# A fixed place for the first layer's weights, two raw places for each layer, and one tile loop on TensorE

## What was changed

Each layer has two raw slots. The first layer's weights of an expert are copied from the slot to `w1_now` before the expert's first tile in the loop: the first half of the columns by ScalarE, the second by GpSimd (tiles 0 and 1 still read slot 0). The second half of `w2_lo` is made by GpSimd, the first by VectorE. TensorE runs one loop over all tiles and always reads `w1_now`. The loads of the expert two further on start when the copy and the split have left the slot free. VectorE makes a longer table with flags and experts by tile. `T_HALF` is computed and not used.

```diff
-    WSLOT = 4
+    WSLOT = 2
...
-        w1s = [sb(f"w1_{i}", [P, DC, F]) for i in range(WSLOT - 1)]
+        w1all = sb("w1all", [P, WSLOT, DC, F])
+        w2all = sb("w2all", [P, WSLOT, FC, D])
...
+        w1_now = sb("w1_now", [P, DC, F])
+        w1s0 = w1all[:, 0, :, :]
...
             def replace(phase, e):
...
+                sp.wait_ge(p.w1_copied, free * 2)
+                sp.sem_inc(carried, 1)
+                sp.wait_ge(p.w1_tail, free * 2)
+                sp.sem_inc(carried, 1)
+                load_behind(x, w1_loaded, w1all, (w1, w1b), tiles)
...
+                sp.wait_ge(p.w2_split, free * 2)
+                sp.sem_inc(carried, 1)
+                sp.wait_ge(p.w2_tail, free * 2)
+                sp.sem_inc(carried, 1)
+                load_behind(x, w2_loaded, w2all, (w2, w2b), tiles)
...
+                def split_w2(t):
+
+                    first_tile, expert = flag_of(pool, phase, T_FIRST, t), expert_of(pool, phase, t)
+                    with pool.If(first_tile > 0):
+                        for n in range(2, 4):
+                            chunks = slice(2 * n, 2 * n + 2)
+                            pool.wait_ge(p.w2_hi_ready, t * 4 + (n + 1))
+                            carry()
+                            g.tensor_tensor(w2_lo[:, chunks, :].bitcast(f32r).unsqueeze(1), w2all[:, ds(expert & 1, 1), chunks, :],
+                                            w2_hi[:, chunks, :].unsqueeze(1), ALU.subtract).then_inc(p.w2_tail, 1)
+                    with pool.Else():
+                        pool.sem_inc(p.w2_tail, 2)
+
+                def copy_w1(t):
+
+                    begins, expert = flag_of(pool, phase, T_BEGIN, t), expert_of(pool, phase, t)
+                    with pool.If(begins > 0):
+                        pool.wait_ge(w1_loaded, weights_loaded(expert + E * phase))
+                        carry()
+                        pool.wait_ge(p.h_ready, t * 2)
+                        carry()
+                        for n in range(2, 4):
+                            g.tensor_copy(w1_piece(w1_now, n), w1all[:, ds(expert & 1, 1), :, n * (F // 4):(n + 1) * (F // 4)].rearrange("p s c f -> p (s c) f")
+                                          ).then_inc(p.w1_tail, 1)
+                    with pool.Else():
+                        pool.sem_inc(p.w1_tail, 2)
...
                     pool.wait_ge(p.loaded, 16 * (t - FIRSTS))
                     load_rows(first_rows[t - FIRSTS], slice(t % RING, t % RING + 1))
 
+                if phase:
+                    pool.wait_ge(p.table_ready, 1)
+                copy_w1(FIRSTS)
                 with pool.If(total > FIRSTS):
                     with pool.Fori(FIRSTS, total) as t:
                         take_row(t, xring[:, ds(t % RING, 1), kept])
                         pool.wait_ge(p.loaded, t * 16 + 16 * (RING - FIRSTS))
                         carry()
                         load_rows(row_of(t + RING), ds(t % RING, 1))
+                        split_w2(t)
+                        copy_w1(t + 1)
                         if phase == 0:
                             scatter_values(t)
...
+                        begin_values(t, first_tile, expert)
+                        relu(t, 0)
+                        if phase == 0:
+                            copy_yT(t)
                         copy_next(t, ds((t + 1) % RING, 1))
-                        relus(t)
-                        end_tile(t)
+                        if phase == 0:
+                            copy_lgT(t)
+                        relu(t, 1)
+                        copy_x(t + 2)
+                        begin_expert(t + 1)
+                        if phase == 0:
+                            router_exp(1, p.shifted, p.exps, t)
...
-                    pe.wait_ge(p.w2_split, t * 4 + 2 * (half + 1))
+                    pe.wait_ge((p.w2_split, p.w2_tail)[half], t * 2 + 2)
...
+                def tile(t):
+                    pe.wait_ge(p.x_copied, t + 1)
+                    carry()
+                    pe.wait_ge(p.w1_copied, t * 2 + 2)
+                    carry()
+                    first_layer(t, P)
...
-                with pe.Fori(0, E // WSLOT) as eo:
-                    for slot in range(WSLOT):
...
-                            with pe.Fori(0, n_e) as te:
-                                t = pe.snap(te + (both >> 5))
-                                pe.sem_inc(p.weights_here, 1)
-                                tile(t, slot)
+                total = pe.value_load(tab(phase, T_CUM, E), min_val=FIRSTS, max_val=NT)
+                with pe.If(total > FIRSTS):
+                    with pe.Fori(FIRSTS, total) as t:
+                        tile(t)
```

More of the change, by code:

```diff
@@ L59, in attention_moe_moe_kernel @@
     RING = 4
-    WSLOT = 4
+    WSLOT = 2
     assert REGION % P == 0
     assert LAST == DH == BLK and 2 * LAST == P and EXT[NI - 1] == S == 4 * P + LAST
-    assert B == WSLOT and NPAIR == DC == FC // 2
+    assert WSLOT == 2 and NPAIR == DC == FC // 2
     PAIRS, TOTAL = B * NPAIR, B * BSTEPS
@@ L128, in attention_moe_moe_kernel @@
         firsts = [[xring[:, 0, :], ys], [xs[1][:, 1, :], xs[1][:, 2, :]]]
-        past = y2T[:, 0:2, :].rearrange("p c (t e) -> p (c t) e", e=E)
+        past, odd = [y2T[:, c:c + 2, :].rearrange("p c (t e) -> p (c t) e", e=E) for c in (0, 2)]
         ident = sb("ident", [P, P])
@@ L164, in attention_moe_moe_kernel @@
         tile_no = sb("tile_no", [P, 2, 32])
-        tables = sb("tables", [P, 3 * 192])
-        tabf, *tabs = [tables[:, n * 192:(n + 1) * 192] for n in range(3)]
+        tables = sb("tables", [P, 3 * 256])
+        tabf, *tabs = [tables[:, n * 256:(n + 1) * 256] for n in range(3)]
         tabf = tabf.rearrange("p (r t) -> p r t", t=32)
@@ L231, in attention_moe_moe_kernel @@
         v_loaded = [sem(f"v_loaded{i}") for i in range(2)]
-        w1_loaded = [sem(f"w1_loaded{i}") for i in range(WSLOT)]
-        w2_loaded = [sem(f"w2_loaded{i}") for i in range(WSLOT)]
+        w1_first, w2_first = sem("w1_first"), sem("w2_first")
+        w1_loaded, w2_loaded = sem("w1_loaded"), sem("w2_loaded")
         first_hi_ready = sem("first_hi_ready")
@@ L297, in pad_ends, with weights_loaded, expert_of, flag_of @@
                 eng.dma_start(queues[phase][ds(row, P), :], pad[:, :]).then_inc(padded, 16)
[L299 to L306, removed]
+        def weights_loaded(x):
+            return x * LOAD + (FIRSTLOAD - LOAD)
+        def expert_of(eng, phase, t):
+            return eng.value_load(tabs[phase][0:1, T_EXPERT, ds(t, 1)], min_val=0, max_val=E)
+        def flag_of(eng, phase, row, t):
+            return eng.value_load(tabs[phase][0:1, row, ds(t, 1)], min_val=0, max_val=1)
+        def w1_piece(w, n):
+            return w[:, :, n * (F // 4):(n + 1) * (F // 4)]
         def heads_of(a, pair):
@@ L385, in _ @@
             load_firsts(0, NI * 16 * (B - 1))
[L387 to L394, removed]
-            def replace(phase, e):
[L398 to L417, removed]
@@ new lines, in load_behind, with load @@
+            def load_behind(x, loaded, to, sources, tiles):
+                def load():
+                    sp.dma_start(to[:, (x + WSLOT) % WSLOT, :, :], sources[(x + WSLOT) // E][(x + WSLOT) % E, :, :].rearrange("p (c n) -> p c n", n=to.shape[-1])
+                                 ).then_inc(loaded, 16)
+                if tiles is None:
+                    load()
+                else:
+                    with sp.If(tiles > 0):
+                        load()
+                    with sp.Else():
+                        sp.sem_inc(loaded, 16)
@@ new lines, in replace @@
+            def replace(phase, e):
+                p, x = ph[phase], E * phase + e
+                free = sp.value_load(tab(phase, T_CUM, T_FREE + e), min_val=FIRSTS, max_val=NT)
+                tiles = sp.value_load(tab(phase, T_N, e + WSLOT), min_val=0, max_val=NT) if e + WSLOT < E else None
+                sp.wait_ge(w1_loaded, weights_loaded(x + 1))
+                if e == 0:
+                    sp.wait_ge(w1_first, FIRSTLOAD)
+                    sp.wait_ge(p.h_ready, 2 * FIRSTS)
+                sp.wait_ge(p.w1_copied, free * 2)
[3 more added lines that the diff above has]
+                load_behind(x, w1_loaded, w1all, (w1, w1b), tiles)
+                sp.wait_ge(w2_loaded, weights_loaded(x + 1))
+                if e == 0:
+                    sp.wait_ge(w2_first, FIRSTLOAD)
+                sp.wait_ge(p.w2_split, free * 2)
[3 more added lines that the diff above has]
+                load_behind(x, w2_loaded, w2all, (w2, w2b), tiles)
@@ L426, in _ @@
                 sp.wait_ge(p.table_ready, 1)
[L427 to L434, removed]
                 if phase == 1:
@@ L438, in _ @@
                     replace(0, E - 1)
-                for e in range(E - 1 if phase == 0 else WSLOT):
+                for e in range(E - 1 if phase == 0 else E - WSLOT):
                     replace(phase, e)
@@ L442, in _ @@
```

(91 more changed lines are left out.)

127 lines of the change are left out of this document (52 added, 75 removed).

## What the kernel has to compute

```python
x = np.ascontiguousarray(attn_out.transpose(0, 2, 1, 3)).reshape(B * S, H * D)
# _moe_ref: tokens gathered by expert, at most `capacity` each
h = np.maximum(np.einsum('ecd,edf->ecf', disp, w1), 0.0)
y = np.einsum('ecf,efd->ecd', h, w2)
out[i] = gate_w[i] * y[expert_idx[i], pos[i]]
# _moe2_ref: only tokens with x @ w_skip > 0
h = np.maximum(xc[mask] @ w1[e], 0.0)
y[mask] = gate_w[mask, None] * (h @ w2[e])
out[do_compute] = xc + y
```

## Baseline

| what | before |
|---|---|
| time, median of 3 (lowest, highest) | 663.04 us (662.81, 664.57) |
| the profiled execution: time, span | 663.4 us, 661.8 us |
| TensorE busy | 642.2 us (97%) |
| VectorE, ScalarE, GpSimd busy | 370.6, 268.5, 214.9 us |
| granted TensorE clock | 0.994 |
| tile period, first stage (320 to 380 us) | 14.46 us |
| tile period at the step from the fourth to the fifth expert | 15.70 us |
| tile period, second stage (580 to 640 us) | 13.07 us |
| tile period, second stage, where an expert begins | 13.07 to 13.26 us |
| tiles on which an expert's `w2` is split in the loops | 5 in the first stage, 6 in the second |

### Its profile

One profiled execution on the slowest core, in us unless ns is written; L12 is line 12 of the kernel. 1 busy time (PEld: TensorE's weight loads), 2 busy tenths in 40 slices (PEclk: granted clock), 3 DMA queues, 4 the chain that ended last, 5 costly groups with the idle time before them and its releaser, 6 DMA issues.

```text
span 661.8 us, 16469 instructions
## 1 busy us (share of the span) xinstructions
PE 642.2 (97%) x5360; PEld 561.3 (85%) x5361; DVE 370.6 (56%) x1033; ACT 268.5 (41%) x657; POOL 214.9 (32%) x336
## 2 busy tenths in 40 slices
PE   7999999999999999999999999999999999999997
PEld 6788777777778888999888889987889998999996
DVE  4887998997887533377444366335611561411144
ACT  4676666666652122255221144224121542321142
POOL 6654457457340322232222223221212321121112
PEclk7999999999999999999999999999999999999999
DMA  7845747536321658113511078850482789411101
GB/s 245 216 160 169 263 152 225 185 122 198 113 75 52 173 182 311 33 39 105 222 32 32 32 285 323 348 222 35 149 326 66 301 327 370 160 48 48 32 18 35
DMA packets 30621, 106.38 MB, mean 161 GB/s; under 512 B 7214, under 2 KB 7726, under 8 KB 28017
## 3 DMA queue, kind: packets, MB, share of 16 engines
q1 hardware_dynamic: 20512, 81.55, 34.8%
q0 software_dynamic: 8912, 22.36, 10.2%
q10 hardware_dynamic: 1152, 1.87, 0.9%
HBM read 83.96 MB, written 28.63 MB: 170 GB/s over the span
## 4 chain that ended last, share of the span: by engine, by line
PE 82%; DVE 7%; DMA 4%; issue 3%; POOL 2%; ACT 1%; ACTq 0%; POOLq 0%; DVEq 0%
PE ps L1567 32%; PE ps L1575 25%; PE ps L1472 6%; PE ps L1416 5%; PE ps L1447 4%; PE ps L1479 3%; DVE negmax L827 2%; DMA rows<-queue 2%; PE ps L1539 2%; PE ps L1407 2%; PE ps L1545 1%; PE ps L1440 1%; PE ps L1553 1%; DMA queue<-pad 1%; ACT probs L1242 1%
## 5 line engine op out<-in xcount | busy, mean ns | idle before, releaser
L1567 PE MATMUL ps<-xT,w 128*128 128x128 f32 x1344 | 159.5, 276 | 1.2 <-issue 1.0
L1567 PEld LDWEIGHTS ps<-xT,w 128*128 128x128 f32 x1344 | 155.2, 192 | 5.0 <-issue 3.0
L1575 PE MATMUL ps<-w_hi,hT_hi 128*128 128x512 f32 x256 | 104.6, 409 | 1.2 <-DVE hT_lo L1096 1.2
L1575 PE MATMUL ps<-w_lo,hT_hi 128*128 128x512 f32 x256 | 100.3, 392 | 0.0
L1575 PE MATMUL ps<-w_hi,hT_lo 128*128 128x512 f32 x256 | 99.9, 390 | 0.0
L1242 ACT ACTIVATE probs<-ps,negmax 128x128 f32<-128x128 f32 (+3 forms) x128 | 66.1, 525 | 50.6 <-DVE negmax L827 50.5
L1567 PE MATMUL ps<-xT,w_last 128*128 128x128 f32 x704 | 86.3, 277 | 0.0
L1567 PEld LDWEIGHTS ps<-xT,w_last 128*128 128x128 f32 x704 | 82.3, 192 | 3.0 <-issue 2.2
L1308 ACT ACTIVATE hT_hi<-ps 128x512 fp32r<-128x512 f32 x64 | 38.0, 593 | 115.1 <-PE ps L1567 115.1
L1096 DVE SCALAR_TENSOR_TENSOR hT_lo<-ps,hT_hi 128x512 fp32r<-128x512 f32 x64 | 44.2, 691 | 63.2 <-ACT hT_hi L1308 60.3
L544 POOL DMA_INDIRECT out<-xs,idxo x32 | 37.4, 1168 | 110.7 <-DVE xs L1129 103.2
(11 more groups left out here) (190 smaller groups left out, 964.7 us busy)
## 6 DMA issues: line engine op xcount, KB each, us to landing
w2all<-in_moe_w SPq DMA_DIRECT2D x10, 2048.0 KB, 13.3
w<-in_moe_w SPq DMA_DIRECT2D x7, 2048.0 KB, 8.3
rows<-queue POOLq DMA_DIRECT2D x36, 257.0 KB, 3.0
w2all<-in_moe_w SPq DMA_DIRECT2D x16, 512.0 KB, 6.9
w<-in_moe_w SPq DMA_DIRECT2D x12, 512.0 KB, 4.7
w_last<-in_moe_w SPq DMA_DIRECT2D x3, 2048.0 KB, 9.2
vn<-in_v SPq DMA_DIRECT2D x16, 320.0 KB, 3.1
out<-pad SPq DMA_DIRECT2D x4, 1152.0 KB, 7.8
```

The costliest lines, as they stand in the source:

```text
L1567: last = mm(hTp[j // 4][:, j % 4, :], w1s[slot][:, c, j * P:(j + 1) * P], xT[:, c, :], start=(c == 0), stop=(c == DC - 1))
L1575: last = mm(yp, h_[:, j, :].bitcast(f32r), w_[:, j, :].bitcast(f32r), start=(j + n == 0), stop=(j == FC - 1 and n == 2))
```

## On the chip

The edit cost 6.8% of the run time.

The changed kernel takes 708.5 us (median; 707.51 to 710.63) against 663.1 us in the same runs: ratio 1.0684, 95% interval 1.0655 to 1.0713. It is 45.4 us slower. The two profiled spans, 707.1 and 661.8 us, differ by 45.3 us.

A forecast was written before the change was run, and what follows sets the result against it. The prediction took TensorE to bound the expert stages, busy 642.2 of 661.8 us. It summed 663 - 3 + 5 + 12 + 13 + 2.5, rounded down to 690 us, with 673 to 702 us in 8 cases of 10.

The forecast's parts named there:

- some 0.5 us on each of 5, 2.5 us: Stage 1, first tiles of experts: TensorE waits for GpSimd's second half of w2_lo, some 0.5 us on each of 5.
- Tile 2 of stage 2: TensorE waits for the second half of w1_now, which GpSimd copies only after its late row load for tile 5: 12 us.
- Tile 2 of stage 1: TensorE waits for the second half of w1_now, which GpSimd copies only after its row load for tile 5: 5 us.
- The longer table: VectorE's longer table of flags and experts by tile should stay hidden; no term in the sum.
- GpSimd's copies for later experts: Copies to w1_now for experts later in the loop should stay hidden; no term in the sum.
- First tiles of stage 2: TensorE waits for GpSimd's second half of w2_lo, 2.2 us on each of 6 tiles: 13 us.
- The saving: One TensorE loop saves the cost of changing bodies: 1.2 us at the fifth expert's step, about 3 us in all.
- The two slots' loads: Weight loads into two raw slots should stay hidden; no term in the sum.

## Review

### Why the prediction was wrong

The prediction was 690 us, from 673 to 702; the time is 708.5. Slower was right, but some 18 of the 45 us came by a way that the prediction did not have, and the sum fell 18.5 us short (it stood at 692.5 and was rounded down).

- **The main cause of the loss** is that GpSimd makes half of `w2_lo`. With that half given back to VectorE and nothing else changed the kernel took 684.5 us: 24 of the 45 us.
- **The step that failed** is the one that gave first tiles of stage 1 "some 0.5 us on each of 5, 2.5 us". They cost 18.5 us. The prediction asked only when GpSimd's product would be ready, and in stage 1 TensorE never waits for that product by the profile; it did not ask what GpSimd's instruction does to VectorE meanwhile. While GpSimd subtracts 128x1024 in 2.37 us, a VectorE operation of 8 columns that reads two tiles of SBUF, the on-chip memory, is held until it ends: 2.27 us for 0.17. The router, which picks the next stage's expert for each row, has three such operations on its way to the one-hot, and TensorE waits for that inside the second layer, 12.8 us in all and 3.9 us at worst. The rest of the 18.5 us are shorter waits and matmuls at a lower clock behind a wait (granted clock 0.72 behind the longest). Shown apart: in the kernel before, two such subtractions for nobody in each loop tile of stage 1 cost 22 us; five memsets, which kept GpSimd busy longer (71.7 against 60.9 us) but read nothing, cost 7 us and held no such operation. The Trainium skill ("SBUF — State Buffer", section "SBUF: two separate sides") has a rule that this follows: a port pair shared by VectorE and GpSimd, held by a GpSimd operation that reads SBUF for its whole length against a VectorE operation with two SBUF inputs. The trace agrees in both halves of it (1.24 us beside a subtraction, 0.17 us beside a memset), and the page would have told of it before the run.
- **Tile 2 of stage 2: predicted 12 us, measured 11.9.** GpSimd's copy came behind its row loads, as predicted. Some of the agreement is luck: of the 11.9 us only 5.9 were a wait for GpSimd's half; 2.4 were one for ScalarE's half, and 3.3 came of TensorE's clock, at 0.76 of full in this stretch, and the prediction had neither. And the wait was one of several on the same order: with only the copies moved ahead the kernel took 714.5 us, because GpSimd also raises the counts `w2_tail` and `w1_tail`, for which TensorE waits, behind the same row loads for tiles that need no work.
- **Tile 2 of stage 1: predicted 5 us, measured 1.6**, with 2.3 us at tile 1 ahead of it. The predicted wait for GpSimd's half did not come: TensorE first waited 2.4 us for ScalarE's, and GpSimd's was made (242.35 to 244.36 us) while the first half's matmuls ran (from 240.38, 3.81 us).
- **The longer table, which was to stay hidden,** cost 2.3 and 2.1 us at tile 1 of the two stages: with the six unused table operations taken out those tiles lost only 1.0 and 0.6 us. The kernel as a whole stayed at 710.2 us, as tile 2 gave it back.
- **GpSimd's copies for later experts, which were to stay hidden,** did not in stage 1: GpSimd's copies of 128x1024 hold the router as its subtractions do, for a shorter time. With `w2_lo` back on VectorE three first tiles of stage 1 still cost 0.6 us each, also with the router's exponential moved ahead of ScalarE's copies, and nothing once ScalarE made GpSimd's copies too.
- **First tiles of stage 2: predicted 13 us, measured 10.0.** A subtraction took 2.37 us and not 2.7; in this stage there is no router to hold. The rate of the 288-element operation was a fair guide. (The Trainium skill, "GPSIMD Engine Reference", section "3.1 Elementwise — side-by-side cycle accounting", gives 4497 ns for a `tensor_tensor` of 2048, so 2.25 us for half as an estimate; it lies near the 2.37 us.)
- **The saving: predicted 3 us, measured 1.7**: 0.7 at the fifth expert, 0.4 and 0.6 at tile 3 of the two stages. With GpSimd's new jobs gone and the order mended the fifth expert gave the predicted 1.2.
- **The two slots' loads, which were to stay hidden,** did so in the changed kernel, where tile 4 of stage 2 lost nothing behind the 11.9 us of tile 2. With GpSimd out of it and the order mended the kernel took 673.9 us, 10.6 above the kernel before, 7.3 of it at tile 4 of stage 2. There the DMA engines were busy all the time, at 422 GB/s where the kernel before moves 148, and row loads went out only every 9 us. Starting the third expert's weights later freed the row loads and made the tile wait for its weights: 672.4 us. That the slots' number and not another part of the change is behind the last 8 to 10 us was argued from these two runs and not shown; the changed kernel with three or four slots was not tried.

### What to carry to other kernels

Before work goes to an idle GpSimd, list what VectorE does in the same stretch: an operation of 0.17 us with two SBUF inputs can become one as long as GpSimd's instruction (2.27 us here), and if TensorE waits for it, the idle engine is the dearest. A semaphore that one engine raises for every tile ties every tile to that engine's whole program order, also where it has nothing to do; moving one of its jobs ahead only moves the wait to the next count. And cuts ahead of a wait that is fixed elsewhere do not show: here the shorter table and the early copies each gave nothing alone (710.2 and 714.5 us for 708.5), and together with the exponential's order they brought 8.6 us once GpSimd was out (682.5 to 673.9), where the shorter table and that order had brought under 2 us with GpSimd in it (685.2 to 683.5).

### What was not expected of the hardware

- Shorter GpSimd subtractions hold VectorE shorter (`eq<-eq,prefer` 0.378 us at most, not 2.267), but 128x128 costs 452 ns and 128x1024 2370 ns, so eight pieces take half as long again as one.
- GpSimd's plain copy of 128x1024 (1.04 us) holds VectorE's two-input operations too: beside it `ohb<-oh,small` took 0.91 us and not 0.17. So it takes no subtraction to pay this.
- Waiting can be paid twice: after waits of 2.4 and 5.9 us, 32 matmuls took 5.44 and 5.30 us where 3.73 is usual (granted clock 0.76), and after one of 4.5 us 6.37 (0.60). It is not paid each time: after waits of 2.39 us in stage 1 and 1.86 us in stage 2 they took 3.81 and 3.84 us, at a granted clock of 1.00, and with `w2_lo` back on VectorE a wait of 1.87 us was followed by 5.47 us. What decides it was not found.
